# Attention into two expert layers: the high part of K in the upper partitions copied by GpSimd instead of ScalarE

## What was changed

From the third head on, GpSimd makes the high part of K in the upper partitions, right after its copy of the same data into the lower ones; ScalarE makes it for the first two heads alone. The semaphore `k_high` is counted up by whichever engine makes the copy.

```diff
@@ gpsimd, split_qk(i, par) @@
                 pool.tensor_copy(K1[par][0:D, :], raw[par][D:P, :]).then_inc(q_split, 1)
                 wait_reg(q_split, i * 3 + 3)
+                if not (type(i) is int and i < 2):
+                    pool.tensor_copy(K1[par][D:P, :], raw[par][D:P, :]).then_inc(k_high, 1)
                 wait_reg(k_high, i + 1)
                 pool.tensor_tensor(K2[par][0:D, :], raw[par][D:P, :], K1[par][D:P, :].bitcast(F32),
                                    ALU.subtract).then_inc(k_split, 1)
@@ scalar @@
             def high_k(i, par):
 
-                act.wait_ge(raw_in[par], (i // 2 + 1) * 16 if type(i) is int else (i - par) * 8 + 16)
-                if not (type(i) is int and i < 2):
-                    act.wait_ge(scores_done, i * TPB - TPB)
+                act.wait_ge(raw_in[par], 16)
                 nc.scalar.activation(K1[par][D:P, :], raw[par][D:P, :], ACT.Copy).then_inc(k_high, 1)
...
                     par = (u // TPB + 1) % 2
-                    if u % TPB == 5 and not last:
-                        high_k(i + 2, 1 - par)
                     if u % TPGR == 0 and not (first and u < TPB):
```

## The computation

```python
mask = q_bucket[:, :, :, None] == k_bucket[:, :, None, :]
scores = scale * np.matmul(q, k.transpose(0, 1, 3, 2))
scores = np.where(mask, scores, -1000000000.0)
scores = scores - np.max(scores, axis=-1, keepdims=True)
attn = np.exp(scores)
attn = attn / (np.sum(attn, axis=-1, keepdims=True) + 1e-09)
return np.matmul(attn, v)
```

## The kernel as it stood

| | |
|---|---|
| time, median of 3 | 745.8 us (745.42 to 746.28) |
| time of the profiled execution | 744.41 us |
| its span | 742.6 us |
| PE busy | 719.3 us (97%) |
| DVE busy | 570.9 us (77%) |
| ACT busy | 500.1 us (67%) |
| POOL busy | 318.7 us (43%) |

### One profiled run, no edit

One profiled execution on the slowest core, in us unless ns is written; L12 is line 12 of the kernel. 1 busy time (PEld: TensorE's weight loads), 2 busy tenths in 40 slices (PEclk: granted clock), 3 DMA queues, 4 the chain that ended last, 5 costly groups with the idle time before them and its releaser, 6 DMA issues. The chain is left out here.

```text
span 742.6 us, 13137 instructions
## 1 busy us (share of the span) xinstructions
PE 719.3 (97%) x4017; PEld 607.1 (82%) x4017; DVE 570.9 (77%) x944; ACT 500.1 (67%) x916; POOL 318.7 (43%) x289
## 2 busy tenths in 40 slices
PE   5999999999999999999999999999999999999996
PEld 4888888989988778888888878778887888878884
DVE  6999999999999666449992181598788787887874
ACT  6888788888887654559993372565656656566562
POOL 7777566778741450000000000155554755557543
PEclk9999999999999999999999999999999999999999
DMA  3811111104133268328991000032322423225221
GB/s 128 291 49 44 53 38 46 59 18 161 40 109 137 100 195 333 117 113 315 353 357 51 0 29 0 30 113 85 113 86 85 167 87 110 90 86 169 85 85 57
DMA packets 40531, 85.05 MB, mean 115 GB/s; under 512 B 5584, under 2 KB 9840, under 8 KB 40496
## 3 DMA queue, kind: packets, MB, share of 16 engines
q1 hardware_dynamic: 37776, 77.01, 30.4%
q0 software_dynamic: 2000, 6.98, 2.8%
q10 hardware_dynamic: 720, 0.64, 0.2%
HBM read 76.82 MB, written 6.68 MB: 112 GB/s over the span
## 5 line engine op out<-in xcount | busy, mean ns | idle before, releaser
L601 POOL TENSOR_TENSOR hres<-hexp,hres 128x512 f32<-128x512 f32 x46 | 59.7, 1298 | 303.7 <-DVE hres L1274 303.6
L668 ACT ACTIVATE pTh<-psA 128x384 fp32r<-128x384 f32 x192 | 83.9, 491 | 38.2 <-PE psA L1382 37.8
L949 DVE TENSOR_TENSOR pTl<-psA,pTh 128x384 fp32r<-128x384 f32 x192 | 97.7, 551 | 8.8 <-ACT pTh L668 7.9
L1376 PE MATMUL psA<-K,Q 128*128 128x384 f32 x384 | 92.5, 364 | 3.3 <-ACT K L705 2.1
L942 DVE TENSOR_SCALAR_CACHE_REDUCE psA<-psA 128x768 f32<-128x768 f32 x96 | 91.8, 956 | 3.2 <-PE psA L1376 3.1
L659 ACT ACTIVATE probs<-psA,negmax 128x768 f32<-128x768 f32 x96 | 87.4, 910 | 2.9 <-DVE psA L942 2.5
L1222 DVE TENSOR_TENSOR wil<-rawi,wih 128x512 fp32r<-128x512 f32 x48 | 79.1, 1650 | 6.6 <-ACT wih L787 6.6
L859 ACT ACTIVATE habs<-psA 128x512 f32<-128x512 f32 x48 | 28.6, 597 | 76.8 <-PE psA L1638 76.8
L1206 DVE SCALAR_TENSOR_TENSOR hTl<-psA,hTh 128x512 fp32r<-128x512 f32 x32 | 21.4, 688 | 73.1 <-ACT hTh L767 72.8
L1382 PEld LDWEIGHTS psA<-ident_r,probs_bits 128*128 128x128 f32 x576 | 59.3, 143 | 17.3 <-issue 6.8
L604 POOL TENSOR_TENSOR hsum<-hsum,hres 128x512 f32<-128x512 f32 x46 | 69.6, 1514 | 8.2 <-POOL hres L601 8.2
(11 more groups left out here) (243 smaller groups left out, 1656.1 us busy)
## 6 DMA issues: line engine op xcount, KB each, us to landing
w2s<-in_moe_w SPq DMA_DIRECT2D x9, 2048.0 KB, 9.4
w1s<-in_moe_w SPq DMA_DIRECT2D x9, 2048.0 KB, 9.1
rawi<-in_moe_w_in SPq DMA_DIRECT2D x48, 256.0 KB, 2.6
rawo<-in_moe_w_out SPq DMA_DIRECT2D x48, 256.0 KB, 2.8
raw<-in_qk SPq DMA_DIRECT2D x16, 384.0 KB, 3.1
vs<-in_v SPq DMA_DIRECT2D x16, 192.0 KB, 2.4
x_rows<-X SPq DMA_DIRECT2D x1, 1728.0 KB, 6.8
x_rows<-X SPq DMA_DIRECT2D x1, 1512.0 KB, 5.5
```

The source lines that it names most:

```text
L668: nc.scalar.activation(pTh[u // TPGR % 2][:, g * TPH:(g + 1) * TPH, u % TPGR * P:(u % TPGR + 1) * P], psA[2][:, g, 0:HALF].rearrange("p (t ...
L949: V.tensor_tensor(pTl[u // TPGR % 2][:, g * TPH:(g + 1) * TPH, cols], psA[2][:, g, 0:HALF].rearrange("p (t n) -> p t n", t=TPH), pTh[u // ...
L1376: last = T.matmul(psA[u % 2][:, h, 0:HALF], qs[par][:, cols], ks[par][:, h * HALF:(h + 1) * HALF], start=start, stop=not start)
```

## Timing with the edit

The kernel needs nearly the same time, 0.3% less.

| | before | changed |
|---|---|---|
| time, median of 12 | 745.51 us (744.98 to 747.35) | 743.88 us (741.56 to 744.73) |
| ratio, 95% interval | | 0.997 [0.996, 0.998] |
| span of the profiled execution | 742.6 us | 742.9 us |

The kernel became faster by 1.6 us, 0.2% (0.3% by the ratio), where 4.4 us were forecast. The two profiled executions don't show it: the one of the changed kernel is its slowest of twelve, at 744.73 us, and the one of the kernel before, at 744.41 us, is faster than any of its twelve. So the page serves for the structure, and the time is looked for in stretches of the traces.

The account below looks back on a forecast made before the run. VectorE was taken to set the pace, with TensorE the next limit. Getting back 0.25 to 0.45 us a head over 14 heads gives 3.5 to 6.3 us; likeliest 4.4 us less, 741.4 us, range 739.0 to 744.6.

Parts of the forecast that it names:

- this slot: ScalarE's K copy at 113.17 to 114.01 us delays the high part of the probabilities; VectorE idles 0.37 us before L949.
- VectorE's idle waits for ScalarE: From 30 to 250 us they add up to 6.6 us, about 0.45 us for each of some 14.5 heads.
- The gain per head: 0.25 to 0.45 us back per head: the first VectorE wait whole, the second (0.20 us, next slot) in part.
- TensorE that kept the rest: In the heads TensorE, also nearly full, soon becomes the next limit, so the second VectorE wait returns only in part.
- at two places only: In the timeline's head, VectorE idles for another engine twice: 0.37 us before L949, and 0.20 us in the next slot.
- Nothing of the added work should be on the path: GpSimd's added 1.0 us a head fits its 3.6 us idle; K2 has 6.6 us margin before TensorE reads it.
- its way to the other side: K2 late at heads 10 to 12, or copies slowing VectorE: 0.2 us a head, no gain, 748.6 us; slower had chance 0.05.
- 14 heads at 0.31 us: The likeliest total: 4.4 us less over 14 heads, within 3.5 to 6.3 us.
- The risk at the gate sums: Between heads 10 and 12 GpSimd also runs the gate sums; 1 us more per head could make K2 late.

Follow-up runs that it names:

- the fastest kernel: The changed kernel without the 1e-9 addition, first weight load one head later and mask pass four slots earlier: 734.96 us, ratio 0.9857 to the kernel before.

## Afterwards

### Why the prediction was right in direction and large in size

The prediction said 741.4 us, 4.4 us less, in a range of 739.0 to 744.6; measured were 743.9 us, 1.6 us less (745.5 before), and 2.7 less when both kernels ran once more with a few register operations added. The time is in the range, and the way to it is only in part the one that was forecast.

**The main cause of the gain**: ScalarE's copy of the high part of K stood in a slot where it held up the engine that sets the pace, VectorE. From the fourth head on a head takes 14.29 us instead of 14.58. Leaving the copy on ScalarE and only making it one slot earlier gives the same, 14.32 us a head and 742.0 us in all. So it is shown that the place of the copy cost the time, not ScalarE's load. The prediction had found this slot in the timeline.

**Where the gain stands** is not where the prediction put it. It added up VectorE's idle waits for ScalarE, 0.45 us a head, and expected them back. Over seven steady heads they are 3.2 us before and 3.0 after, 0.03 us a head less. What did shrink is the time of one small VectorE pass, the addition of 1e-9 to the softmax sums: 8.2 us to 7.1, 0.16 us a head, over half of the 0.29. That the gain per head fell into the forecast range is therefore in part luck.

**The gain per head**, forecast as 0.25 to 0.45 us: measured 0.29, in the range but near its foot. It was not TensorE that kept the rest, as the prediction had it: with the small addition left out of both kernels the changed one comes down to 13.64 us a head, and to 736.5 us in all. That addition runs twice a head beside a GpSimd pass and mostly waits for it, 0.4 to 0.7 us instead of 0.15. These waits count as busy time, and the prediction, which saw VectorE idle "at two places only", read them as work. Without the addition the same change is worth 0.62 us a head (14.26 to 13.64). That the waits alone, and not the pass itself and its semaphore turn, kept the difference is argued and not shown. How the 0.29 us divide between the copy's slot and the moved GpSimd passes can't be told either: adding a GpSimd pass alone, with nothing taken from ScalarE, shortened the steady heads too, by 0.17 us, and moving ScalarE's copy alone, by 0.26 us.

**"Nothing of the added work should be on the path"**: this is the step that failed. GpSimd has indeed the room, and the low part of K is ready 5.3 us ahead of its use. But the copy moved GpSimd's pass for that low part by 1 us, and a VectorE pass that makes a mask, once in the kernel, then fell under it: 1.16 us instead of 0.26, and the step between the last two heads 15.0 us instead of 14.1. Made four slots earlier the mask takes 0.19 us, and that step 14.0 us. With the added pass alone the whole kernel is 1.1 us slower. The prediction had named the kind of thing in its way to the other side (GpSimd's copies slow VectorE by sharing their way into memory), but as a cost in every head; in the changed kernel it was a cost in one place, and in the steady heads the waits got shorter.

**The sum.** It took 14 heads at 0.31 us, 4.4 us. The traces give 3.1 us from the eleven steps between heads 3 and 14 and -0.9 us from the last one, 2.2 us together, the same in three pairs of executions. The first three heads hide the rest: a wait of TensorE for small copies queued behind the first weight load, 0.2 to 1.5 us long, is in seven of the ten traces with that load in its old place, of either kernel; that it takes back what the heads before it had won is argued. With that load one head later the changed kernel took 1.15 us less and the old one 0.6, neither clear of the noise. Between 1.6 and 2.7 us, measured for nearly the same pair of kernels, nothing here decides; both fit 2.2 us and a start that varies by up to 2 us.

**The risk at the gate sums**, heads 10 to 12, where GpSimd has more to do, did not come in the changed kernel: 56.7 us for the four heads from 10 to 14, against 57.8. It did come, with 1.1 us, when a second GpSimd copy was added and ScalarE's copy kept.

### What to carry to other kernels

Before work is moved off a saturated path, look whether the same engine can do it one slot earlier, in a wait it has anyway: here that gave as much as handing it to another engine. A pass whose time in the trace varies (0.15 to 0.7 us for 384 numbers) is waiting, even where the profile calls it busy; compare its end with the ends of the other engine's passes, and look where in them it starts. And the work added to GpSimd cost here nothing by its length but by what it moved: list the small SBUF passes of VectorE that its later passes will cover.

### What the runs showed of the hardware

- A VectorE `tensor_scalar` of 128x3 elements, SBUF to SBUF, ends 0.02 to 0.04 us after the GpSimd pass that runs when it starts, and takes up to 1.82 us by that instead of 0.15. Beside one kind of GpSimd pass (64x768, f32 to f32 with a scalar, 2.12 us) it depends on where it starts: up to 0.68 us into that pass it ends at 0.84 to 0.85 us, from 0.69 to 1.29 us it takes 0.16 to 0.17 us, and from 1.37 us on it waits for the end (92 cases in ten traces, none otherwise). Why this pass lets others by in its middle is open. A `tensor_tensor` with two SBUF inputs waited for the end too (1.16 us against 0.19). The reciprocal of the same 128x3 elements never waited (0.16 to 0.18 us).
- A DMA of 64x768 f32 from the lower to the upper partitions made GpSimd wait 3.8 us on average, up to 8.7, where an engine copies the same in 0.83 us. The DMA stood in SyncE's fixed order among others, so this is not its transfer time alone.
- In the two kernels whose attention ended earliest (those with `den` out and the load later) the mean granted clock from 260 to 300 us was 0.96 of full speed; in the one nearest to them it was 1.00. The part behind the attention took 521.2 and 521.3 us there, and 518.5 to 520.1 us in the others. By an estimate from the two levels, 2.4 and 1.2 GHz, a mean of 0.96 over 40 us is 3.2 us at the lower one, which costs 1.6 us. The clock began to fall at the end of a stretch of 5 us in which TensorE was busy for 3.90 us (its longest wait, 0.56 us, was for ScalarE). Two stretches of the fastest kernel (length, then busy time of PE, PEld, DVE, ACT and POOL, clock, DMA share, GB/s):

```profile
265.00:270.00 5.00, 3.90 (x32) 3.37 (x31) 2.91 (x5) 2.76 (x5) 0.00 (x0) 0.96 0.44 121
270.00:275.00 5.00, 5.00 (x17) 3.96 (x17) 5.00 (x6) 0.65 (x2) 0.00 (x0) 0.70 1.01 402
```

The changed kernel has such a pause as well, at the full clock:

```profile
275.00:280.00 5.00, 3.73 (x30) 3.16 (x30) 2.78 (x5) 2.98 (x6) 0.00 (x0) 1.00 0.42 126
```

So the pause alone doesn't explain the fall, and what set it off was not tried.
